# A routed two-layer network after local attention: transposes moved between the two halves of a product, splits and loads reordered

### Which function is being tuned?

```python
def _moe_ref(x, w_skip, w_gate, w1, w2):          # x: 3072 x 512
    do_compute = x @ w_skip > 0
    out = x.copy()
    xc = x[do_compute]
    logits = xc @ w_gate
    e_idx = np.argmax(logits, axis=1)
    probs = softmax(logits)                       # shortened
    gate_w = probs[np.arange(len(xc)), e_idx]
    for e in range(8):
        mask = e_idx == e
        h = np.maximum(xc[mask] @ w1[e], 0.0)     # 512 -> 1024
        y[mask] = gate_w[mask, None] * (h @ w2[e])
    out[do_compute] = xc + y
    return out

def _moe2_ref(x, w_gate, w_val, w_out):           # 512 -> 1536 -> 512
    gate = 1.0 / (1.0 + np.exp(-(x @ w_gate)))
    return (gate * (x @ w_val)) @ w_out
```

### What does the change do?

The transposes of the next slot's rows are issued between the two halves of the second product, in place of ahead of it. The pieces of the next expert's weights are split two behind each of the first two evictions of the hidden rows and four behind the last, in place of two behind each. In the last expert's first slot `sums_of(1)` stands ahead of the low part of the next slot's rows. GpSimd issues the first load of `rrow` once the load of `srow` has landed; ahead of its loop it waits for the padding of one region alone, and for the other five ahead of its first scatter. The counter `ids_done` is merged into `past_done`. In `first_step` the fills of x's last quarter come one product sooner on TensorE, and `sums_of(2)` comes sooner on VectorE.

```diff
@@ -328,7 +328,7 @@
         rows_done = sem("rows_done")
         past_done = sem("past_done")
         place_done = sem("place_done")
-        ids_done = sem("ids_done")
+        third_padded = sem("third_padded")
         scattered = [sem(f"scattered{i}") for i in range(NQ // 2)]
         tab_done = sem("tab_done")
         first_n_done = sem("first_n_done")
...
@@ -425,6 +425,7 @@
         def windows(qi):
             return (P, KW) if qi == 0 else (0, KW)
 
+        PIECES = ((0, 1), (2, 3), (), (4, 5, 6, 7))
         W0_LOADS = {4: (4,), 5: (5,), 6: (6,), 8: (7,)}
         W0_SPLITS = {(0, 6): 0, (0, 9): 1, (0, 11): 2, (1, 9): 3, (1, 11): 4, (2, 9): 5, (2, 11): 6, (3, 9): 7}
 
...
@@ -712,10 +713,10 @@
 
                 ids = token_id[:, b - 1]
                 pool.tensor_scalar(xs[(b - 1) % 2][:, :, DM + 1], ids, float(-SKIPPED), None, ALU.add)\
-                    .then_inc(ids_done, 1)
+                    .then_inc(past_done, 1)
                 pool.wait_ge(ldiff_done, b)
                 pool.tensor_scalar(row_past[:], passed_by[:], 1.0 / PASSED, None, ALU.mult).then_inc(past_done, 1)
-                pool.wait_ge(past_done, 2 * b - 1)
+                pool.wait_ge(past_done, 3 * b - 1)
                 pool.tensor_tensor(row_past[:], row_past[:], ids, ALU.mult).then_inc(past_done, 1)
 
             def all_scattered(b):
...
@@ -736,7 +737,7 @@
                     to = row_f[:].unsqueeze(2) if n == 1 else folded[:, :, 0:n]
                     link(pool.tensor_tensor(to, src[:, :, 0:n], src[:, :, n:2 * n], ALU.add), 2 + i)
                     src, n = folded, n // 2
-                pool.wait_ge(past_done, 2 * b)
+                pool.wait_ge(past_done, 3 * b)
                 link(pool.tensor_tensor(row_f[:], row_f[:], row_past[:], ALU.add), FOLDS + 2)
                 if b > 1:
                     all_scattered(b - 1)
...
@@ -746,7 +747,7 @@
 
                 pool.wait_ge(rows_done, b)
                 pool.wait_ge(gates_done, b)
-                pool.wait_ge(ids_done, b)
+                pool.wait_ge(past_done, 3 * b)
                 pool.wait_ge(x_final, NQ * b)
                 pool.wait_ge(zeroed, 16)
                 if b == NB:
...
@@ -799,14 +800,14 @@
             pool.wait_ge(first_padded, 32)
             pool.wait_ge(st_done, 1)
             pool.dma_start(srow[:], second).then_inc(srow_in, 16)
+            pool.wait_ge(srow_in, 16)
             pool.dma_start(rrow[:], table[0:SLOT, :].rearrange("(t p) c -> p t c", p=P)).then_inc(rrow_in, 16)
-            pool.wait_ge(srow_in, 16)
             for e in range(2, NE):
                 row = pool.value_load(ends[0:1, e:e + 1], min_val=e * REGION, max_val=e * REGION + NTOK)
                 pool.dma_start(table[bass.ds(row, SLOT), :].rearrange("(t p) c -> p t c", p=P), pad[:])\
-                    .then_inc(rest_padded, 16)
+                    .then_inc(rest_padded if e > 2 else third_padded, 16)
             final = pool.value_load(tab[0:1, 9 + NE:10 + NE], min_val=NE - 1, max_val=ALLSLOTS - 4)
-            pool.wait_ge(rest_padded, 16 * (NE - 2))
+            pool.wait_ge(third_padded, 16)
             for t in range(NQ // 2):
                 pool.wait_ge(mixed_stored[t], 16 * NB)
             def scatter_slot(slot, last=False):
...
@@ -822,6 +823,7 @@
                 pool.wait_ge(st_done, slot + 2)
                 alone(pool)
                 pool.dma_start(srow[:], rows_of(slot + 2)).then_inc(srow_in, 16)
+                pool.wait_ge(rest_padded, 16 * (NE - 3))
                 scatter_slot(slot)
                 pool.wait_ge(y_scattered, 32 * slot + 32)
                 alone(pool)
...
@@ -1068,7 +1070,7 @@
                 dve.wait_ge(place_done, NB + 1)
                 dve.tensor_reduce(row_f[:], place_f[:], AX.X, ALU.add).then_inc(place_done, 1)
                 dve.wait_ge(place_done, NB + 2)
-                dve.wait_ge(past_done, 2 * NB)
+                dve.wait_ge(past_done, 3 * NB)
                 dve.tensor_tensor(row_f[:], row_f[:], row_past[:], ALU.add).then_inc(row_done, 1)
                 dve.wait_ge(row_done, 1)
                 dve.wait_ge(spot_done, 1)
...
@@ -1229,12 +1231,11 @@
                     dve.scalar_tensor_tensor(hTl[:, 2 * j:2 * j + 2].rearrange("p c r -> p (c r)"), banks[j][:], 0.0,
                                              hTh[:, 2 * j:2 * j + 2].rearrange("p c r -> p (c r)").bitcast(f32),
                                              ALU.max, ALU.subtract).then_inc(h_lo, 1)
-                    if pieces:
-                        pieces(2 * j)
-                        pieces(2 * j + 1)
-                low_of_rows(slot + 1)
+                    for n in PIECES[j] if pieces else ():
+                        pieces(n)
                 if pieces == first_weights:
                     sums_of(1)
+                low_of_rows(slot + 1)
                 dve.wait_ge(rrow_in, 16 * slot + 16)
                 alone(dve)
                 dve.tensor_copy(dest[:], rrow[:, :, DM + 1])
...
@@ -1439,6 +1440,7 @@
                 for k in range(2):
                     dve.wait_ge(b12_hi, k + 1)
                     dve.tensor_tensor(b12l[:, k], b12[:, k], b12h[:, k].bitcast(f32), ALU.subtract).then_inc(b12_lo, 1)
+                sums_of(2)
                 for k in range(2):
                     first_x(B22, all_banks[4 + k], k)
                 for k in range(2):
...
@@ -1460,7 +1462,6 @@
                 dve.wait_ge(gate_b_done, 1)
                 dve.wait_ge(c22_summed, 1)
                 dve.tensor_tensor(hid[:, 0, HALF:], gate_b[:], all_banks[3], ALU.mult).then_inc(hid_done, 1)
-                sums_of(2)
 
             total = dve.value_load(tab[0:1, 8 + NE:9 + NE], min_val=NE, max_val=ALLSLOTS - 3)
             dve.wait_ge(delta_hi, 1)
...
@@ -1560,9 +1561,8 @@
                     act.wait_ge(g1_done, 4 * slot + j + 1)
                     act.activation(hTh[:, 2 * j:2 * j + 2].rearrange("p c r -> p (c r)"), banks[j][:], ACT.Relu)\
                        .then_inc(h_hi, 1)
-                    if piece:
-                        piece(2 * j)
-                        piece(2 * j + 1)
+                    for n in PIECES[j] if piece else ():
+                        piece(n)
                 high_of_rows(slot + 1)
                 if piece == first_weights:
                     high_of_weights(1)
...
@@ -1977,10 +1977,11 @@
                                         sTh[:, c, :], sTl[:, c, :], c == 0, c == KC - 1)
                         if f % 2:
                             ins.then_inc(g1_done, 1)
-                    slot_transposes(slot + 1)
                     pe.wait_ge(w_hi, 8 * e + 8)
                     pe.wait_ge(w_lo, 8 * e + 8)
                     for t2 in range(2):
+                        if t2:
+                            slot_transposes(slot + 1)
                         rows = slice(t2 * P, (t2 + 1) * P)
                         for f in range(FC):
                             if t2 == 0 and f % 2 == 0:
...
@@ -2108,10 +2109,10 @@
                 for q in (B11, B21):
                     pe.wait_ge(x_lo, x_parts(0, q, 1))
                 straight(all_banks[0], ((*w11, *x11), (*w12, *x21)), c11_done)
-                straight(all_banks[1], ((*w21, *x11), (*w22, *x21)), c21_done)
                 for k in range(2):
                     pe.wait_ge(t1_done, k + 1)
                     first_fill(2, k, all_banks[4 + k])
+                straight(all_banks[1], ((*w21, *x11), (*w22, *x21)), c21_done)
                 pe.wait_ge(b12_lo, 2)
                 pe.wait_ge(x_lo, x_parts(0, B22, 1))
                 straight(all_banks[2], ((*w11, *x12), (*w12, *x22)), c12_done)
```

### What does the profiler show before the change?

How to read it: one execution, slowest core, us unless ns; L and a number is a source line. 1 busy time by engine, 2 the same in 40 slices (tenths; PEclk the granted TensorE clock), 3 DMA queues, 4 the chain that set the end, 5 groups by cost and what they waited for, 6 DMA issues and landing times.

```text
span 974.7 us, 16872 instructions
## 1 busy us (share of the span) xinstructions
PE 957.3 (98%) x5648; PEld 801.4 (82%) x5649; DVE 653.2 (67%) x1522; ACT 510.7 (52%) x1086; POOL 206.8 (21%) x229
## 2 busy tenths in 40 slices
PE   8999999989999999999999999999999999999998
PEld 6777777878898989877888888888888888888887
DVE  6887877755666255577777767567687747776653
ACT  5888888344444144354445555444554634445443
POOL 2405143722111111203232100232320012222100
PEclk9999999999999999999999999999999999999999
DMA  7677675788777265323121243512122442120242
GB/s 260 251 291 275 254 264 188 263 314 280 280 244 242 65 237 199 115 108 129 44 66 44 76 140 123 165 60 62 47 66 87 129 130 65 44 65 5 88 139 94
DMA packets 59660, 146.14 MB, mean 150 GB/s; under 512 B 6336, under 2 KB 12480, under 8 KB 59584
## 3 DMA queue, kind: packets, MB, share of 16 engines
q1 hardware_dynamic: 52624, 120.92, 37.0%
q0 software_dynamic: 6960, 24.27, 7.2%
HBM read 116.77 MB, written 28.40 MB: 149 GB/s over the span
## 4 chain that ended last, share of the span: by engine, by line
PE 91%; DMA 3%; DVE 2%; issue 1%; ACT 1%; POOL 0%; DVEq 0%; POOLq 0%; ACTq 0%; SPq 0%
PE bank L2025 34%; PE bank L1772 13%; PE bank L1774 12%; PE bank L1773 12%; PE bank L1788 5%; PE bank L1798 5%; PE bank L1814 5%; PE bank L1828 2%; DMA wraw<-in_w_dram 1%; PE bank L2015 1%; PE bank L1766 1%; DMA srow<-row_table 1%; PE bank L1954 1%; PE bank L1939 1%; DMA row_table<-xs,row_i 0%
## 5 line engine op out<-in xcount | busy, mean ns | idle before, releaser
L2025 PE MATMUL bank<-xh,ws_h 128*128 128x512 f32 x490 | 190.9, 390 | 1.6 <-ACT p L1695 1.6
L2025 PE MATMUL bank<-xl,ws_h 128*128 128x512 f32 x490 | 190.6, 389 | 0.0
L2025 PE MATMUL bank<-xh,ws_l 128*128 128x512 f32 x490 | 190.6, 389 | 0.0
L843 POOL TENSOR_TENSOR p<-p,p 128x512 f32<-128x512 f32 x35 | 46.3, 1323 | 391.0 <-DVE p L1404 391.0
L1772 PE MATMUL bank<-woh,hh 128*128 128x512 f32 x288 | 112.9, 392 | 0.0
L1774 PE MATMUL bank<-woh,hl 128*128 128x512 f32 x288 | 112.2, 389 | 0.0
L1773 PE MATMUL bank<-wol,hh 128*128 128x512 f32 x288 | 112.1, 389 | 0.0
L2025 PEld LDWEIGHTS bank<-xh,ws_h 128*128 128x128 f32 x490 | 92.0, 188 | 21.4 <-ACT p L1695 2.1
L2025 PEld LDWEIGHTS bank<-xh,ws_l 128*128 128x128 f32 x490 | 92.0, 188 | 19.2
L2025 PEld LDWEIGHTS bank<-xl,ws_h 128*128 128x128 f32 x490 | 92.0, 188 | 19.0
L1511 ACT ACTIVATE prob<-score,lowest 128x256 f32<-128x256 f32 (+1 forms) x192 | 91.3, 481 | 7.3 <-DVE lowest L996 7.3
(11 more groups left out here) (266 smaller groups left out, 2010.9 us busy)
## 6 DMA issues: line engine op xcount, KB each, us to landing
wraw<-in_w_dram SPq DMA_DIRECT2D x64, 512.0 KB, 6.2
graw<-in_w_gated_dram SPq DMA_DIRECT2D x36, 512.0 KB, 3.6
woraw<-in_w_out_dram SPq DMA_DIRECT2D x72, 256.0 KB, 2.6
raw<-in_qk_dram SPq DMA_DIRECT2D x48, 336.0 KB, 6.4
vs<-in_own_prev_dram SPq DMA_DIRECT2D x16, 768.0 KB, 5.0
mixed<-xs SPq DMA_DIRECT2D x12, 512.0 KB, 3.2
xq<-mixed SPq DMA_DIRECT2D x12, 512.0 KB, 6.3
out_dram<-ostage SPq DMA_DIRECT2D x22, 256.0 KB, 2.0
```

Of the source, the lines that this page charges most:

```text
L843: pool.tensor_tensor(p7[:], p7[:], p1[:], ALU.add).then_inc(u3_done, 1)
L2025: ins = pe.matmul(bank, w[:, a + k], x[:, q, k], start=(first and k == 0 and i == 0), stop=(k == 1 and i == 2), skip_group_check=not first)
```

### How long did it take before?

| | |
|---|---|
| time, median of 3 | 977.41 us (976.43 to 980.11) |
| profiled execution: time, span | 976.39 us, 974.7 us |
| TensorE busy | 957.3 us, 98% of the span |
| VectorE, ScalarE, GpSimd busy | 653.2, 510.7, 206.8 us |
| share of TensorE in the chain that ended last | 91% |
| TensorE busy from 190 to 215 us | 22.24 of 25.00 us |
| TensorE busy from 386 to 412.7 us | 25.50 of 26.70 us |
| TensorE busy from 412.7 to 442 us | 26.10 of 29.30 us |

### What happened to the run time?

| | before | after |
|---|---|---|
| time, median | 977.0 us (974.12 to 980.11) | 969.74 us (967.4 to 970.67) |
| profiled execution: time, span | 976.39 us, 974.7 us | 968.62 us, 966.9 us |
| TensorE idle in the span | 17.4 us | 13.4 us |
| mean granted clock of TensorE, profiled execution | 0.998 | 1.000 |

The account below looks back on a forecast made before the run. TensorE, busy for 98% of the span, was taken to bound the kernel, so only its waits could be won. 6.7 us won less 2.3 given back made 4.4 us; the forecast was 973.3 us, range 970.8 to 976.8.

Parts of the forecast that it names:

- 6.7 us won: First and second slots and first step: TensorE waits that should go, 3.6 us in the slots and 3.1 us in the step.
- a wait was priced by its recorded length (2.7 us in the first slot): First slot: TensorE's 2.7 us wait for the second slot's rows should go, covered by 5.6 us of second-product matmuls.
- The first step was forecast at 3.1 us: First step: splitting of x's last quarter covered (1.5 us) and the copy of p1 no longer late (1.6 us).
- The short waits for `hTl`: Start of the second product: 0.9 us of short waits should go, with no w2 split ahead of the fourth eviction.
- The give-back of 2.3 us in the last slot: Last slot: result rows taken 2.3 us later, behind the next rows' low part, delaying scatter and reload of x.
- The way to the slower side: Eight slots: bunched w2 pieces start each 1.2 us late, outweighing the gain by 9.6 us, about 983 us; slower chance 0.07.

### Why was the prediction too cautious?

The forecast was 973.3 us with a range from 970.8 to 976.8. Its sum was 6.7 us won and 2.3 given back, 4.4 us net, which gives 973.0 us; the forecast stands 0.3 above its own sum. The median is 969.74 us, below the range. The direction was right; the sum was too small.

- **Main cause: the transposes moved between the halves of the second product.** TensorE no longer stands 2.7 us in the first slot for the second slot's rows. With the transposes alone put back, the first slot went from 23.37 to 26.41 us, and the kernel took 971.35 us: by the ratios, 3.5 of the 7.6 us went. This mechanism was forecast, with its place. The largest other part is the first step, 3.7 us, also forecast.
- **The step that failed: a wait was priced by its recorded length (2.7 us in the first slot), with nothing for what comes behind it.** The first slot won 4.7 us. First, in the profiled execution of the kernel before, the granted clock fell behind the wait: 0.57 on average from 206 to 210 us, eight transposes in 1.91 us in place of 1.04. With TensorE kept busy through the wait by eleven extra matmuls the clock stayed at 1.00 and the slot was 1.7 us shorter (26.40 and not 28.09). Second, a wait is counted from the end of the last matmul's record, and matmuls overlap: a matmul of 512 columns has a record of 0.39 us, but the next starts 0.23 us after it (256 columns: 0.28 and 0.12), so 0.16 us more are lost than the record of the wait says, and the start behind the pause costs 0.06 to 0.11 us again. A slot with 2.81 us of wait, and the clock at 1.00, was 3.0 us longer than one without. The undercount is 0.3 us in the first slot (3.0 and not 2.7) and 0.5 us for the two waits of the first step.
- **In the medians the share of the clock is not known.** The mean clock was under 1.000 in six of the eight executions of the changed kernel too, and in 20 of 23 of the kernel before that were timed beside the experiments. The executions at 1.000 took 967.4 and 968.6 us with the change and 975.1, 975.2 and 978.0 without it, not timed side by side: 6.5 us apart or more. So the clock is hardly what put the median outside the range. The undercount is in every execution, and slots two to eight can give more than they did in the profiled one (below); beyond that the surplus of the medians stays open.
- **The Trainium skill** (TensorE: Matmul & The Clock Gate, Part 1: The HAM clock gate) says that the clock is halved when TensorE has been idle. By that, the fall to 0.57 behind the wait of 2.69 us agrees. The Trainium skill says in the same section that the same kernel reaches the full clock at another point from run to run. These traces show the like for the fall, though in two programs: 0.57 behind 2.69 us, 1.00 behind 2.81 us.
- **The first step was forecast at 3.1 us and gave 3.7.** Both waits there (1.5 and 1.6 us) went, as stated; the undercount, about 0.25 us for each, is nearly all of the surplus. The prediction gave each part of the change the wait that it ends, and that isn't how they share it. With the fills of x's last quarter put back alone that stretch lost 1.74 us, with the sums of the weights put back alone 0.95, and without both 3.67: with the early fills the second wait is 0.7 us and not 1.6.
- **The short waits for `hTl` were forecast to go with 0.9 us.** They were placed at the start of the second product; they lay near the end of its first half (5.1 us behind its start in the second slot), in the second and third slots. Slots two to eight gained 0.8 us in the profiled execution, which still had short waits of 0.4 and 0.3 us. Three more profiles have the same code up to the last slot; slots two to eight took from 163.70 to 165.14 us in the four, against 165.73 before, so the gain here is from 0.6 to 2.0 us by the execution. What the forecast did not see is how much hangs on the order of the splits: with the splits put back to two behind each eviction, and the transposes moved, the kernel took 977.38 us, as much as the kernel before.
- **The give-back of 2.3 us in the last slot was right, 2.2 us, with one cause too few.** The result rows came 2.2 us later behind the slot's fourth eviction, and the wait for the reload of x grew from 1.3 to 3.4 us. With the result rows taken ahead of the low part of the next slot's rows, this came back (16.27 us from the fourth eviction to the first high part of x, in place of 18.48). But with the transposes alone put back the rows were still 1.5 us late, since VectorE waits 1.4 us for the splits bunched behind the last eviction, and with the splits alone put back they were 2.2 us late. The moved transposes are enough to cause the delay, and undoing them alone does not undo it.
- **The way to the slower side, each slot late by 1.2 us because four splits stand behind the last eviction, did not come.** In two further profiles of the same slots all of the eight ahead of the last took 23.37 to 23.39 us; in the changed kernel's own profile the second and third took 24.03 and 23.95.
- **0.7 us of the difference lies outside the stages that the forecast worked on.** 0.4 of it is there within 9 us of the start, in eight matmuls that the change does not touch (1.38 us before, 0.93 after). They took 0.93 us in every profile of the changed kernel and its variants and 1.65 in the kernel before with TensorE kept busy, and no run shows why. The 0.3 behind the first step are 0.1 to 0.3 in those variants.

In numbers, of the 7.8 us between the spans: 4.4 as forecast, 1.7 for the clock, 0.8 for the undercounted waits, 0.7 outside, and 0.2 in rounding and in the short waits.

### What carries over to other kernels?

In a kernel whose TensorE is busy for 98%, price a wait of TensorE by the distance between the starts of the same two matmuls with and without it, and look at the granted clock of the stretch behind it: a pause of 2.7 us cost 4.7 in the profiled pair, 1.7 of them by a fall of the clock that does not come each time. Work moved to cover a wait takes slack from whatever stood behind it, so read at once which eviction, load or split was living on that slack; here the moved transposes were worth nothing without the reordered splits (977.38 us, as before). And making one stage faster sends TensorE sooner into the next load: the kernel before, with TensorE kept busy through its first wait, won 1.7 us in one slot and lost 4.8 in the next.

### What did the runs show of the hardware?

Whether the granted clock falls behind a pause isn't settled by the length of the pause, in the range seen here. The table has TensorE's waits of over 2 us in the eight profiles, without the 3.1 us at the very start of each, which have no TensorE work ahead of them. All but the two of the kernel before are of the changed kernel with one part put back, or of the changed kernel itself.

| wait of TensorE | clock behind it |
|---|---|
| 2.4 us (transposes put back, reload of x) | fell, 0.50 from 410 to 412 us |
| 2.7 us (kernel before, first slot) | fell, 0.57 over 4 us |
| 2.8 us (transposes put back, first slot) | stayed at 1.00 |
| 3.0 us (sums of the weights put back, reload of x) | stayed at 1.00 |
| 3.4 us (changed kernel, reload of x) | stayed at 1.00 |
| 3.5 us (fills of x's last quarter put back, reload of x) | fell, 0.62 over 4 us |
| 3.6 us (splits put back, reload of x) | fell, 0.50 from 414 to 418 us |
| 3.9 us (kernel before, kept busy through the first slot's wait, second slot) | fell, 0.57 over 4 us |

Behind waits of up to 1.6 us, as in the first step of the kernel before, it stayed at 1.00. In the eight executions of the changed kernel the mean clock goes with the time: 967.4 and 968.6 us at 1.000, 969.4 to 970.6 at 0.998, 970.6 and 970.7 at 0.996. That is a spread of 3 us, but the clock isn't shown to be all of it: among 23 executions of the kernel before, one at 1.000 took 978.0 us and one at 0.996 took 975.6, and slots two to eight alone, with short waits or without, differ by 1.4 us between profiles of the same code.
